# The first sequence's third transform step in two passes over its groups

### What is the reference?

```python
def reference(x, mu_k, mu_r, w_k, w_v, w_r, w_gate, w1, w2, capacity):
    X = fft(fft(x, axis=1), axis=2).real                     # x: (4, 3072, 256)
    prev = X shifted by one token, zeros ahead
    xk, xr = mu_k * X + (1 - mu_k) * prev, mu_r * X + (1 - mu_r) * prev
    k = maximum(xk @ w_k, 0)                                 # w_k: (256, 1024)
    x3 = sigmoid(xr @ w_r) * (k * k @ w_v)                   # w_v: (1024, 256)
    # x3 as 12288 rows: top-1 of 8 experts, capacity 384 rows each, in order
    e = argmax(x3 @ w_gate); out[row] = gate * (maximum(x3 @ w1[e], 0) @ w2[e])
```

### Which lines change?

The four batches of the first sequence's third step become two passes. The near pass computes the near columns of groups 0 to 5 together with all of group 12, then those of groups 6 to 11; the far pass computes the far columns of groups 0 to 5, then 6 to 11. The edge product moves ahead of both passes and into bank 7. The mix of the first tile waits for the near sums and near mirrors alone; the far copies, sums and mirrors stand between the operations of the mix on ScalarE and VectorE. Three matmuls that keep TensorE busy behind the third step (L1445 and L1446) go. Two waits on the far sums are added: before the first gate products, and before the first tile's rows are turned.

```diff
...
+SIX = [(0, 6), (6, 12)]
+LAST_Q = SG - 1
+NEAR_MIRRORS = [(1, 6 * JS), (6 * JS, N1 // 2)]
+FAR_MIRRORS = [(1, 6 * JS), (6 * JS, 12 * JS), (12 * JS, N1 // 2)]
...
@@
         return rows[:, NEAR:N2 - NEAR]
+    NEAR_COLS = 2 * NEAR * JS
+    first_edge_bank = banks[7]
+    near_pairs, far_pairs = [h_pair, v_pair], [r_pair, (banks[6], banks[7])]
+
+    def near_of(bank, k):
+
+        lo, hi = SIX[k]
+        return bank[:, 0:NEAR_COLS * (hi - lo)].rearrange("p (b s r) -> p b s r", b=2, s=NEAR)
+
+    def far_of(bank, k):
+
+        lo, hi = SIX[k]
+        return bank[:, 0:(SCOLS - NEAR_COLS) * (hi - lo)].rearrange("p (s r) -> p s r", s=N2 - 2 * NEAR)
+
+    def last_of(bank):
+
+        at = NEAR_COLS * (SIX[0][1] - SIX[0][0])
+        return bank[:, at:at + SCOLS].rearrange("p (s j) -> p s j", j=JS)
+
     edge_bank = banks[6]
     opening_banks = hb + vb
@@
                 sp.wait_ge(setup, 3)
                 sp.wait_ge(edge_drained, 1)
                 for half in near_mirrored:
-                    sp.wait_ge(half, QUADS)
+                    sp.wait_ge(half, len(NEAR_MIRRORS))
                 place_edge(slice(0, NEAR), near_edge_in)
                 sp.wait_ge(s3_mirrored, DH * QUADS)
                 place_edge(slice(NEAR, N2), edge_in)
@@
                         act.wait_ge(s3_summed, DH * (QUADS * seq + g) + k + 1)
                         nc.scalar.activation(part(mirror(1 - h, lo, hi)), part(by_s(h)[:, :, lo:hi]), ACT.Copy).then_inc(done[1 - h], 1)
-                def edge_out(seq):
+                def edge_out(seq, bank=edge_bank):
                     act.wait_ge(edge_full, seq + 1)
                     act.wait_ge(edge_in, 32 * seq)
-                    nc.scalar.activation(edge[:, 0:JOWN], edge_bank[0:N2, 0:JOWN], ACT.Copy)
-                    nc.scalar.activation(edge[:, JOWN:N1], edge_bank[0:N2, 1:N1 // 2][:, ::-1], ACT.Copy).then_inc(edge_drained, 1)
+                    nc.scalar.activation(edge[:, 0:JOWN], bank[0:N2, 0:JOWN], ACT.Copy)
+                    nc.scalar.activation(edge[:, JOWN:N1], bank[0:N2, 1:N1 // 2][:, ::-1], ACT.Copy).then_inc(edge_drained, 1)
+
+                def copy_near(k):
+                    width = NEAR_COLS * (SIX[k][1] - SIX[k][0]) + (SCOLS if k == 0 else 0)
+                    act.wait_ge(s3_odd_full, k + 1)
+                    nc.scalar.activation(odd_copy[:, k, 0:width], near_pairs[k][0][:, 0:width], ACT.Copy).then_inc(s3_odd_copied, 1)
+
+                def copy_far(k):
+                    width = (SCOLS - NEAR_COLS) * (SIX[k][1] - SIX[k][0])
+                    act.wait_ge(s3_odd_full, len(SIX) + k + 1)
+                    act.wait_ge(near_summed, DH * (2 + k))
+                    nc.scalar.activation(odd_copy[:, k, 0:width], far_pairs[k][0][:, 0:width], ACT.Copy).then_inc(s3_odd_copied, 1)
+
+                def near_mirror(k, h):
+                    act.wait_ge(near_summed, DH if k == 0 else 3 * DH - 1 + (1 - h))
+                    lo, hi = NEAR_MIRRORS[k]
+                    nc.scalar.activation(outer(mirror(1 - h, lo, hi)), outer(by_s(h)[:, :, lo:hi]), ACT.Copy).then_inc(near_mirrored[1 - h], 1)
+
+                def far_mirror(k):
+                    lo, hi = FAR_MIRRORS[k]
+                    if k < len(SIX):
+                        act.wait_ge(s3_summed, 2 * DH * (k + 1))
+                    for h in (1, 0):
+                        nc.scalar.activation(inner(mirror(1 - h, lo, hi)), inner(by_s(h)[:, :, lo:hi]), ACT.Copy).then_inc(s3_mirrored, 1 if k < len(SIX) else 2)
                 def first_dft():
                     for c in range(len(CHUNKS)):
@@
                     nc.scalar.activation(wr[:, 0, :, :], raw_wr[:, :, :], ACT.Copy).then_inc(wr_high, 1)
                     act.wait_ge(wv_in, 16)
                     nc.scalar.activation(wv[:, 0, WV_HALVES[0], :], raw_wv[:, WV_HALVES[0], :], ACT.Copy).then_inc(wv_high, 1)
-                    copy_odd(0, first_quads, 0)
-                    copy_odd(0, first_quads, 1)
-                    mirrors(0, 0, outer, near_mirrored)
-                    mirrors(0, 0, inner)
-                    edge_out(0)
-                    copy_odd(0, first_quads, 2)
-                    mirrors(0, 1, outer, near_mirrored)
-                    copy_odd(0, first_quads, 3)
-                    mirrors(0, 2, outer, near_mirrored)
-                    mirrors(0, 3, outer, near_mirrored, (1, 0))
+                    edge_out(0, first_edge_bank)
+                    copy_near(0)
+                    copy_near(1)
+                    for k in range(len(NEAR_MIRRORS)):
+                        for h in (1, 0):
+                            near_mirror(k, h)
                     act.wait_ge(half_raw, 1)
                     nc.scalar.activation(xk[:, 0, 0, HALVES[0]], xk_raw[:, 0, HALVES[0]], ACT.Copy).then_inc(half_high, 1)
                     act.wait_ge(raw_ready, 1)
                     nc.scalar.activation(xk[:, 0, 0, HALVES[1]], xk_raw[:, 0, HALVES[1]], ACT.Copy).then_inc(x_high, 1)
+                    copy_far(0)
                     high_part(OPENING[1], 0, 1)
-                    mirrors(0, 1, inner)
-                    mirrors(0, 2, inner)
+                    copy_far(1)
                     high_part(OPENING[2], 0, 2)
+                    far_mirror(0)
                     high_part(OPENING[3], 0, 3)
-                    mirrors(0, 3, inner, order=(1, 0))
+                    far_mirror(2)
+                    far_mirror(1)
                 def high_part(i, n, k):
                     high, raw, h = MIXED[i]
@@
                         op = (ALU.add, ALU.subtract)[h]
                         nc.vector.tensor_tensor(straight(h, g), of_group(even, g), of_group(odd_copy[:, g % 2], g), op).then_inc(s3_summed, 1)
+                def near_sums(k):
+                    lo, hi = SIX[k]
+                    even = near_pairs[k][1]
+                    dve.wait_ge(s3_even_full, k + 1)
+                    dve.wait_ge(s3_odd_copied, k + 1)
+                    for h in (1, 0):
+                        op = (ALU.add, ALU.subtract)[h]
+                        nc.vector.tensor_tensor(outer(by_s(h)[:, :, JS * lo:JS * hi]), near_of(even, k), near_of(odd_copy[:, k], k), op).then_inc(near_summed, 1)
+
+                def last_sums():
+                    for h in (1, 0):
+                        op = (ALU.add, ALU.subtract)[h]
+                        nc.vector.tensor_tensor(by_s(h)[:, :, JS * LAST_Q:JS * SG], last_of(near_pairs[0][1]), last_of(odd_copy[:, 0]), op).then_inc(near_summed, 1)
+
+                def far_sums(k):
+                    lo, hi = SIX[k]
+                    even = far_pairs[k][1]
+                    dve.wait_ge(s3_even_full, len(SIX) + k + 1)
+                    dve.wait_ge(s3_odd_copied, len(SIX) + k + 1)
+                    for h in (1, 0):
+                        op = (ALU.add, ALU.subtract)[h]
+                        nc.vector.tensor_tensor(inner(by_s(h)[:, :, JS * lo:JS * hi]), far_of(even, k), far_of(odd_copy[:, k], k), op).then_inc(s3_summed, 2)
+
                 def preceding(h, n):
                     return xt[:, h, OFFSET[n]:OFFSET[n] + WIDTH[n]]
@@
                         even_out(0, first_pairs, i)
                     dve.wait_ge(wr_high, 1)
                     nc.vector.tensor_tensor(wr[:, 1, :, :], raw_wr[:, :, :], wr[:, 0, :, :].bitcast(fp32), ALU.subtract).then_inc(wr_split, 1)
-                    for g in range(QUADS - 1):
-                        sums(0, first_quads, g)
-                    sums(0, first_quads, QUADS - 1, (1, 0))
+                    near_sums(0)
+                    last_sums()
+                    near_sums(1)
                     dve.wait_ge(consts_in, 16 * CONSTS)
-                    dve.wait_ge(s3_summed, DH * QUADS)
-                    dve.wait_ge(near_mirrored[0], QUADS)
+                    dve.wait_ge(near_summed, 3 * DH)
+                    dve.wait_ge(near_mirrored[0], len(NEAR_MIRRORS))
                     dve.wait_ge(mixed, 1)
                     for k, half in enumerate(HALVES):
                         dx = nc.vector.tensor_tensor(xr_raw[:, 0, half], xt[:, 0, half.start + 1:half.stop + 1], xt[:, 0, half], ALU.subtract)
@@
                     dve.wait_ge(raw_ready, 1)
                     mix(OPENING[1], 0)
                     low_part(OPENING[0], 0, 0)
-                    dve.wait_ge(near_mirrored[1], QUADS)
+                    far_sums(0)
+                    dve.wait_ge(near_mirrored[1], len(NEAR_MIRRORS))
                     dve.wait_ge(near_edge_in, 32)
                     difference(1, 0)
                     mix(OPENING[2], 0)
@@
                     low_part(OPENING[2], 0, 2)
                     mix(OPENING[3], 0)
                     low_part(OPENING[3], 0, 3)
+                    far_sums(1)
                     nc.vector.tensor_scalar(next_slot[:, :], expert_no, float(cap), None, ALU.mult)
                     nc.vector.tensor_scalar(limit[:, :], expert_no, float(cap), float(cap), ALU.mult, ALU.add)
@@
```

(48 more changed lines are left out.)

### What does the profiler show before the change?

The page is one execution under the profiler, slowest core; times in us unless marked ns, Lnnn a source line. Parts: engine busy times, 40 slices in busy tenths (PEclk is TensorE's granted clock), DMA queues, the critical chain, the costliest instruction groups (busy, mean ns, idle before and its releaser), DMA issues.

```text
span 573.1 us, 9683 instructions
## 1 busy us (share of the span) xinstructions
PE 562.3 (98%) x3275; PEld 483.0 (84%) x3275; DVE 433.4 (76%) x1044; ACT 310.3 (54%) x669; POOL 95.2 (17%) x100
## 2 busy tenths in 40 slices
PE   8999999999999999999999999999998999999996
PEld 5978888888888888888888788889988999999995
DVE  4689898977777598797978677678777767776672
ACT  2675546453644656455554454645557656666551
POOL 1620303020302003022030110203110222102222
PEclk9999999999999999999999999999999999999999
DMA  8419986151430001610210000004306854446000
GB/s 339 140 48 184 343 290 204 57 203 56 140 110 14 12 1 51 224 45 6 63 40 2 6 31 1 4 30 141 134 18 222 313 197 145 141 154 203 29 29 27
DMA packets 40583, 62.99 MB, mean 110 GB/s; under 512 B 4278, under 2 KB 30727, under 8 KB 40524
## 3 DMA queue, kind: packets, MB, share of 16 engines
q1 hardware_dynamic: 36828, 55.75, 30.5%
q0 software_dynamic: 3696, 6.52, 3.2%
HBM read 39.77 MB, written 26.49 MB: 116 GB/s over the span
## 4 chain that ended last, share of the span: by engine, by line
PE 94%; DVE 3%; issue 1%; ACT 1%; POOLq 0%; DVEq 0%; ACTq 0%
PE bank L314 59%; PE bank L1748 7%; PE bank L1504 5%; PE bank L1749 4%; PE bank L1403 3%; PE bank L1388 3%; PE bank L1415 3%; PE bank L1455 2%; PE bank L404 1%; PE bank L1465 1%; PE bank L1695 1%; PE bank L1517 1%; DVE xt L1034 1%; PE bank L1708 0%; PE bank L1705 0%
## 5 line engine op out<-in xcount | busy, mean ns | idle before, releaser
L314 PE MATMUL bank<-k,wv 128*128 128x512 f32 (+2 forms) x672 | 154.5, 380 | 0.0
L314 PEld LDWEIGHTS bank<-k,wv 128*128 128x128 f32 x672 | 121.6, 188 | 22.3
L314 PE MATMUL bank<-xk,wk 128*128 128x512 f32 (+2 forms) x492 | 116.0, 382 | 0.0
L715 POOL DMA_INDIRECT dispatched<-rows,slot x53 | 57.4, 1083 | 333.4 <-DVE slot L1156 321.5
L845 ACT ACTIVATE relu<-bank 128x512 f32<-128x512 f32 (+2 forms) x114 | 64.7, 571 | 69.4 <-PE bank L314 54.4
L314 PEld LDWEIGHTS bank<-xk,wk 128*128 128x128 f32 x492 | 88.5, 188 | 15.5
L1185 DVE TENSOR_TENSOR square<-relu 128x512 f32<-128x512 f32 (+2 forms) x113 | 74.3, 659 | 32.7 <-ACT relu L845 29.2
L840 ACT ACTIVATE k<-square 128x512 fp32r<-128x512 f32 (+2 forms) x113 | 68.1, 602 | 14.6 <-DVE square L1185 14.2
L1180 DVE TENSOR_TENSOR k<-square,k 128x512 fp32r<-128x512 f32 (+2 forms) x112 | 73.6, 657 | 2.9 <-ACT k L840 2.9
L1748 PE MATMUL bank<-down_w,he 128*128 128x512 f32 x184 | 65.8, 399 | 0.0
L1349 DVE SCALAR_TENSOR_TENSOR he<-bank,he 128x384 fp32r<-128x384 f32 x64 | 35.6, 557 | 31.2 <-ACT he L966 30.8
(11 more groups left out here) (160 smaller groups left out, 819.5 us busy)
## 6 DMA issues: line engine op xcount, KB each, us to landing
out_rows<-blank SPq DMA_DIRECT2D x16, 768.0 KB, 4.4
raw_up<-in_moe_w SPq DMA_DIRECT2D x8, 1024.0 KB, 5.5
raw_down<-in_moe_w SPq DMA_DIRECT2D x8, 1024.0 KB, 9.1
got<-dispatched SPq DMA_DIRECT2D x16, 409.5 KB, 3.0
x_area<-in_x SPq DMA_DIRECT2D x9, 384.0 KB, 6.1
y<-in_x SPq DMA_DIRECT2D x9, 384.0 KB, 6.7
dispatched<-blank SPq DMA_DIRECT2D x1, 3276.0 KB, 21.5
x_first<-in_x SPq DMA_DIRECT2D x3, 768.0 KB, 6.0
```

The source lines that it names most:

```text
L314: done = nc.tensor.matmul(bank, w, x, start=first and i == 0, stop=last and i == len(terms) - 1)
L715: nc.gpsimd.indirect_dma_start(out=slots_dram, out_offset=bass.IndirectOffsetOnAxis(ap=slot[:, g:g + 1], axis=0), in_=rows[:, g, :], in_of ...
```

### How long did it take before?

| What | Value |
|---|---|
| Median of 3 runs (lowest to highest) | 576.55 us (574.51 to 576.75) |
| The profiled execution: its own time / its span | 574.98 / 573.1 us |
| PE / DVE / ACT busy, of the span | 98% / 76% / 54% |
| PE's share of the chain that ended last | 94% |
| Granted TensorE clock, mean | 0.998 |
| VectorE's last operation on the second step's output (L1025) ends | 23.25 us |
| First LDWEIGHTS of the opening products (L1531) | 31.84 us |
| VectorE: `difference(1, 0)` (L1042) starts | 33.44 us |
| ScalarE: one relu of 128x512 (L845, at 40.36 us), one mirror of 128x320 (L776) | 0.58, 0.47 us each |
| ScalarE: copy of 128x480 (L770) | 0.57 us |

### Faster or slower?

Run time went up by 2.0%.

The changed kernel takes 586.17 us (median of 4, 585.52 to 589.43) against 575.53 us (median of 4, 574.44 to 576.75) for the kernel before: a ratio of 1.0196, 95% interval 1.016 to 1.0233 (the two medians alone give 1.0185). The profiled execution took 586.18 us, its span is 584.3 us (573.1 before), and the mean granted TensorE clock is 0.983 (0.998 before).

What follows compares the result with a forecast made beforehand. After a serial start TensorE is busy nearly all the time, so its entry into the first tile's stream counts. 2.1 us won at the start ends as about 1 us lost through the late relu: 577.2 us, range 575.0 to 579.2 us.

Steps and rivals of the forecast that it cites:

- A 40-column record costs 0.06 us and an 80-column one 0.073 us: TensorE's near and far passes: 48 narrow records at 0.06 us, then 48 far records at some 0.073 us each.
- The clock stays where it is: TensorE's matmuls: the forecast named no clock change and gave it no size.
- The mix starts 2.1 us earlier: First tile's mix: near pass ends near 27.1 us, so the mix starts near 28.1 us instead of 30.18 us.
- The opening products start 1.3 us earlier: TensorE after the far pass: held until about 30.6 us, it starts the opening products 1.3 us earlier than 31.87 us.
- Far sums and far mirrors delay the first relu, and with it the up product that needs its bank: First relu on ScalarE starts 1.5 us late, near 40.0 us; some 1.1 us reaches TensorE at the fifth up product.
- The strongest way to slower was narrow work as dear as wide, 579.5 us: Five-column PSUM runs make narrow matmuls and sums cost like wide, about 579.5 us; chance of over 0.5% slower 0.08.
- The late matmuls go at no cost: Behind the third step: the forecast gave no term to removing the matmuls that keep TensorE busy.

### Why was the prediction wrong?

The main cause of the measured loss is TensorE's clock. In the near pass the change runs pairs of a 128-column stationary load and a 40-column matmul, and the granted clock falls from 2.4 to 1.2 GHz at about 28.4 us and stays there until about 45 us, over the rest of the near pass, the whole far pass and the first opening products. With 120 columns streamed instead of 40 in the near matmuls, and the banks and VectorE's near sums laid out to suit, the clock held and the kernel took 578.63 us instead of 586.17 us. That is about 7.5 us of the loss, or 7.1 us by the ratios to the kernel before in either measurement (1.0196 and 1.0072). With the far matmuls widened instead and the near ones left at 40 columns the clock fell all the same, and the kernel took 585.87 us. What is left, 1.0072 of the kernel before or 4.1 us, is the split itself: mostly the second set of stationary loads (100 records of 128 stationary columns instead of 52), in part the later relu.

The prediction added 2.1 us won at the start of the mix to what the far work takes back, and forecast about 1 us lost (577.2 us). Its steps:

- *A 40-column record costs 0.06 us and an 80-column one 0.073 us.* This step failed first. It was drawn between the edge product's record (13 moving, 24 stationary columns, 0.055 us) and the third step's (120 moving, 128 stationary columns, 0.112 us), as if moving columns made the difference. At the full clock 40 columns took 2.73 / 24 = 0.114 us, 80 columns 5.5 / 48 = 0.115 us, 100 columns the same and 120 columns (1.53 + 1.34 + 2.69) / 48 = 0.116 us. Between 40 and 120 moving columns the cost did not change. At the lower clock it did not either: 40 columns (the later ones of a run in which the clock fell early) took 4.99 / 24 = 0.208 us, 80 and 100 columns 0.215 us. The edge's 0.055 us goes with 24 stationary columns; that the load of the stationary columns sets the pace is the reading that fits all of these. The term for both passes was 48 x 0.06 + 4 x 0.112 + 48 x 0.073 = 6.8 us. With the clock held they took 1.53 + 0.22 + 1.34 + 0.22 + 2.68 + 5.34 = 11.3 us (both passes widened, two far mirrors on GpSimd), and in the changed kernel 17.5 us. The Trainium skill, "TensorE: Matmul & The Clock Gate", section LDWEIGHTS, gives a load's time as its columns divided by 1.2 in ns whatever the rows, an estimate of 107 ns for 128 columns; the traces agree at the full clock, with 0.112 to 0.116 us a record, while at the lower one a record took 0.215 us. By that sentence the narrow records would not have been priced at 0.06 us.
- *The clock stays where it is.* The prediction doesn't name the clock and so put its cost at nothing, and this omission is the larger error. Before the change the mean clock was 0.998 and every slice of the page read 9, although TensorE stood idle for 0.51 us ahead of the opening products. The risk came with the narrow matmuls: the chain's narrow, far and first two opening rows took 3.88 + 10.31 + 3.49 + 1.20 = 18.9 us in the changed kernel, and 2.68 + 5.34 + 1.94 + 0.93 = 10.9 us with the clock held: 8.0 us of the span's 11.2. The Trainium skill, same page, section "What's actually happening", says that the gate goes by how busy the engine has been recently; here the rows of matmuls and of weight loads both read 1.00 in the microseconds ahead of the fall, so a full row doesn't show that the clock will hold.
- *The mix starts 2.1 us earlier.* It started at 32.32 us, 2.1 us later, since the near pass ended at 31.2 us and not at 27.1 us. With the clock held it started at 30.64 to 30.99 us, still later than the 30.18 us before, and by 0.9 us when both are counted from the end of the second step. Narrow sums and mirrors cannot help when the narrow matmuls take as long as full ones.
- *The opening products start 1.3 us earlier.* They started 9.4 us later, and with the clock held 2.7 to 3.1 us later (3.2 us counted from the end of the second step). The 48 extra records take some 5.4 us and the third step starts 0.67 us later, behind the second step's last output; the 2.9 us between third step and opening products that they fill don't make up for it.
- *Far sums and far mirrors delay the first relu, and with it the up product that needs its bank.* The mechanism is right and was shown where the clock is held: the relu began at 42.36 us behind the far mirrors, and TensorE waited 0.39 us for a relu at 48.11 us. With the matmuls left unsplit, and only the last groups' near sums put first and their far sums inside the mix, the kernel was 1.6 us slower than before. Its mix started only 0.1 us earlier, counted from the third step. In the changed kernel the delay of the relu was hidden, since the relu waited 4.50 us for TensorE.
- *The strongest way to slower was narrow work as dear as wide, 579.5 us.* That is near what the changed kernel costs when the clock holds (578.4 to 578.6 us), but the agreement is partly luck: the reason given was five-column runs in PSUM, and with the columns laid out group after group the narrow records cost the same. That it left out the clock is why the measured time lies 6.7 us above it.
- *The late matmuls go at no cost.* The prediction gave their removal no term. Taken out of the kernel before, and nothing else changed, they left it at 576.71 us, 2.3 us slower; why is open, since the one trace of that kernel shows no fall of the clock.

The missing late matmuls are not the cause of the large loss: put back into the changed kernel behind the far pass they left it at 589.55 us. Nor is the 0.67 us gap ahead of the edge product: filled, the kernel took 586.19 us. Nor is the place of the columns in PSUM: laid out group after group the kernel took 589.04 us.

### What carries over to other kernels?

Before splitting a matmul by its moving columns, price the second stationary load: here 40, 80 and 120 moving columns cost the same beside a load of 128 stationary ones, so each half cost as much as the whole. And read the granted clock with any change that lets TensorE stream fewer columns for each load, since a full busy row doesn't show it; here the kernel with added columns that nobody needs was the faster one, by 7.5 us. Work taken out ahead of a start and put back inside the stage behind it is not gone: it has to fit into idle time of the engines that carry that stage.

### What did the runs show of the hardware that was not expected?

- The clock fell to half with TensorE never idle: both its rows read 1.00 from 24 to 45 us. It had 12 records in the last microsecond at the full level (40 columns each).
- Once it was down, wider matmuls didn't bring it back quickly: with 100 columns in the far pass it stayed down for that whole pass (10.3 us) and returned only in the opening products, at 43 to 44 us.
- With 80 columns a record the clock held when it was up at the start of the pass (1.0 throughout, 578.63 us).
- The fall isn't at the same place in every execution: 26 us in one, 28.4 us in another of the same code up to there, that is 2.4 and 4.4 us after the first 40-column matmul; and 585.3 against 589.0 us or more in executions of one kernel, at mean clocks of 0.984 and 0.978.
